# Attention scores from a query without zero halves: one 48-row matmul per head in place of one 128-row matmul per pair of heads

## The chip, the cores and the metric

The kernel runs on one core of one Trainium2 chip. The metric is the device time of one execution in microseconds (us), given as the median of several runs. TensorE (PE; its weight loads are shown apart as PEld), VectorE (DVE), ScalarE (ACT), GpSimd (POOL) and the DMA queue of SyncE (SP) work side by side and wait for one another through semaphores.

## What is computed

A gated linear attention over 4 batches, 8 heads, 768 tokens and 48 numbers per head, then two MLPs over the 3072 tokens:

```python
f = sigmoid(f_logit)
for t in range(768):
    state = f[:, :, t, :, None] * state + einsum('bhd,bhe->bhde', k[:, :, t], v[:, :, t])
    y[:, :, t] = einsum('bhd,bhde->bhe', q[:, :, t], state)
x = y.transpose(0, 2, 1, 3).reshape(3072, 384)
h = x @ moe_w_in;  x = (h * tanh(softplus(h))) @ moe_w_out          # 384 -> 2048 -> 384
out = (sigmoid(x @ moe2_w_gate) * (x @ moe2_w_val)) @ moe2_w_out    # 384 -> 1536 -> 384
```

The change is in the attention alone.

## The kernel before

The attention goes through 24 chunks of 128 tokens, six for each batch. The number of a chunk is `g`, its place in the batch `n`. The eight heads lie as four pairs: head `2a` of pair `a` on partitions 0 to 47, head `2a+1` on partitions 64 to 111. Partitions 48 to 63 and 112 to 127 are padding. Every engine runs its own hand-written list, software-pipelined over the chunks. For one step of the loop the lists are:

- DVE: `scans` of chunk n (running products of the gates, `prefix` L570 and backwards `suffix` L572), `mask` of n-1 (the scores times the causal mask into `probs`, L597), `decay` of n (`totals` L579, `rtotal` L581, the decayed query `qb` L583 and key `kb` L586), `x_low` of n-3 (L621), `carry` of n-2 (the state, L608 and L614, or a memset L606 at the end of a batch).
- ACT: `gates` of n (L398, L399), `k_rows` of n-2 (L420), `x_high` of n-4 (L431), `q_scaled` of n-1 (L410), `y_rows` of n-3 (L426).
- PE: `scores` of n-1 (L754, then transposes of the key L760), `features` of n-3 (L792), `values` of n-2 (L772 and L777, then the state's addition L783).
- SP's queue loads gates, keys, queries and values for later chunks (L257, L269), and then one 192 KB piece of the MLPs' weights for each chunk (L276, L279). Ahead of the key load it waits for the key transposes (L760), ahead of the value load for the state's addition (L783), and the weights are behind the value load.
- POOL splits each piece of weights into a high and a low part as it lands (L371, L373).

The scores of a pair are one matmul. Its weights are the 128 rows of the pair's keys, and its moving operand is `qt`, in which each head has its own 128 columns with zeros in the other head's rows. GpSimd writes the zeros once (L346); ScalarE writes the two halves of a pair with an operation each (L410), so eight a chunk. All data of the attention are 32-bit floats, and the trace shows two matmul records with a weight load each for a matmul of 32-bit floats (one for a transpose). The two banks of `s_ps` hold four heads each.

Of the kernel before, what the change touches and what calls it, by code (L numbers as in the profile page):

```python
# [20 lines left out]
ACT = mybir.ActivationFunctionType  # L21
F32 = mybir.dt.float32
# [3 lines left out]
P = 128  # L26
B, H, S, D = 4, 8, 768, 48
# [3 lines left out]
C = 128  # L31
NCH = S // C
PAIRS = H // 2
HALF = P // 2
# [38 lines left out]
def wait(eng, sem, value):  # L73

    if not isinstance(value, int) or value > 0:
        eng.wait_ge(sem, value)


def attention_mlp_mlp(nc, q, k, f, v, w_in, w_out1, w_gate, w_val, w_out2, out):
    with ExitStack() as ctx:  # L80
        def sem(name):
            return ctx.enter_context(nc.semaphore(name))
# [5 lines left out]
        def sb(name, shape, dt, at=None):  # L88
            size = 4
            for n in shape[1:]:  # L90
                size *= n
            size = (size + 31) // 32 * 32
            where = top[0] if at is None else at[0]
            t = nc.alloc_sbuf_tensor_at(name, shape, dt, offset=where)
            if at is None:
                top[0] += size
            else:
                at[0] += size
            return t
# [12 lines left out]
        at = [shared]  # L112
        xb = sb("xb", [P, 2, PAIRS, C], F32, at)
        kb = sb("kb", [P, 3, PAIRS, C], F32, at)
        vb = sb("vb", [P, 3, DM], F32, at)
        prefix = sb("prefix", [P, PAIRS, C], F32, at)
        suffix = sb("suffix", [P, PAIRS, C], F32, at)
        qt = sb("qt", [P, PAIRS, 2, C], F32, at)
        kt_sb = sb("kt_sb", [P, 2, PAIRS, P], F32, at)
        state = sb("state", [P, PAIRS, 2 * D], F32, at)  # L120
        first = sb("first", [P, PAIRS, C], F32, at)
# [5 lines left out]
        rtotal = sb("rtotal", [P, 2, PAIRS], F32, at)  # L127
        assert at[0] <= nc.sbuf_usable_end, at
        late = (SLOTS - LATE) * DM * 4
        at = [base + late]  # L130
        qb = sb("qb", [P, NCH, PAIRS, C], F32, at)
        assert at[0] <= base + SLOTS * DM * 4, at
        at = [base + SLOTS * DM * 4 + late]
        probs = sb("probs", [P, 2, H, C], F32, at)
# [7 lines left out]
        at = [shared]  # L142
# [5 lines left out]
        at = [at[0] - NSET * 4 * TILE * 4]  # L148
# [7 lines left out]
        s_ps = bank[0:2]  # L156
        y_ps = bank[2][:, 0:DM]
# [11 lines left out]
        pads_done = sem("pads_done")  # L169
# [8 lines left out]
        total_done, rtotal_done, qt_done, attention_over = sem("total_done"), sem("rtotal_done"), sem("qt_done"), sem("attention_over")  # L178
# [51 lines left out]
        def run_a(eng, lead, tail, step):  # L230
            run(eng, B, NCH, lead, tail, step)
# [111 lines left out]
        @block.gpsimd  # L343
        def _(pool):
            pool.memset(qb[:, :, :, :], 0.0).then_inc(pads_done, 1)
            pool.memset(qt[:, :, :, :], 0.0).then_inc(pads_done, 1)  # L346
            pool.memset(ident[:, :], 0.0).then_inc(const_done, 1)
            pool.memset(causal[:, :], 1.0).then_inc(const_done, 1)

            pool.memset(consts[:, 8:9], 0.0).then_inc(stored, 16)  # L350
            pool.wait_ge(const_done, 2)
            pool.affine_select(out=ident[:, :], in_=ident[:, :], compare_op=ALU.not_equal, fill=1.0, base=0,
                               pattern=[[-1, P]], channel_multiplier=1).then_inc(const_done, 1)

            pool.affine_select(out=causal[:, :], in_=causal[:, :], compare_op=ALU.is_ge, fill=0.0, base=0,
                               pattern=[[1, C]], channel_multiplier=-1).then_inc(const_done, 1)

            def split(unit, hi, lo):

                s = unit % STAGES  # L360
                pool.wait_ge(raw_in[s], 16 * (unit // STAGES + 1))
                pool.tensor_copy(hi, raw[:, s, :]).then_inc(w_hi_done, 1)  # L362
                pool.wait_ge(w_hi_done, unit + 1)
                pool.tensor_tensor(lo, raw[:, s, :], hi.bitcast(F32), ALU.subtract).then_inc(w_ready, 1)

            def split_unit(b, n):

                unit, s = b * NCH + n, n % STAGES
                hi, lo = whi[:, bass.ds(unit, 1), :].squeeze(1), wlo[:, bass.ds(unit, 1), :].squeeze(1)
                pool.wait_ge(raw_in[s], (b * (NCH // STAGES) + n // STAGES + 1) * 16)  # L370
                pool.tensor_copy(hi, raw[:, s, :]).then_inc(w_hi_done, 1)  # L371
                pool.wait_ge(w_hi_done, unit + 1)
                pool.tensor_tensor(lo, raw[:, s, :], hi.bitcast(F32), ALU.subtract).then_inc(w_ready, 1)  # L373

            run_a(pool, 0, 0, split_unit)
            pool.wait_ge(attention_over, 1)
            for unit in range(SLOTS - LATE, SLOTS):
                split(unit, whi[:, unit, :], wlo[:, unit, :])
            for n in range(3 * J2):

                if n < SLOTS:
                    pool.wait_ge(acc_done, (NPASS - 1) * J1 * TP + (n // 2) * TP + TP)
                    split(SLOTS + n, whi[:, n, :], wlo[:, n, :])
                else:

                    if n == SLOTS:
                        pool.wait_ge(acc_done, NPASS * J1 * TP)
                    split(SLOTS + n, whi2[:, n - SLOTS, :], wlo2[:, n - SLOTS, :])
# [3 lines left out]
        def _(act):  # L392
# [8 lines left out]
            def q_scaled(b, n):  # L401

                g = b * NCH + n
                act.wait_ge(rtotal_done, g + 1)
                act.wait_ge(qdec_done, g + 1)
                wait(act, scores_done, g)
                for a in range(PAIRS):
                    for par in range(2):
                        rows = slice(par * HALF, (par + 1) * HALF)
                        ins = act.activation(qt[rows, a, par, :], qb[rows, n % NCH, a, :], ACT.Copy, scale=rtotal[rows, n % 2, a:a + 1])  # L410
                    ins.then_inc(qt_done, 1)

            def k_rows(b, n):

# [18 lines left out]
            def attention(b, n):  # L433
                for lag, do in ((0, gates), (2, k_rows), (4, x_high), (1, q_scaled), (3, y_rows)):
                    if at := lag_a(b, n, lag):
                        do(*at)
# [104 lines left out]
        def _(dve):  # L541
# [14 lines left out]
            dve.memset(halves[HALF:P, 1:2], 1.0).then_inc(zeroed, 1)  # L556
            dve.memset(last[:, :, C - 1:C], 1.0).then_inc(zeroed, 1)
            dve.wait_ge(zeroed, ZEROED)
            dve.wait_ge(pads_done, 2)

            def flat(tile):
                return tile[:, :, :].rearrange("p a t -> p (a t)")
# [180 lines left out]
        def _(pe):  # L743
# [3 lines left out]
            def scores(b, n):  # L747

                g = b * NCH + n
                pe.wait_ge(kdec_done, g + 1)  # L750
                wait(pe, probs_done, 2 * g)
                for a in range(PAIRS):
                    pe.wait_ge(qt_done, PAIRS * g + a + 1)
                    mm = pe.matmul(s_ps[a // 2][:, (a % 2) * 2 * C:(a % 2 + 1) * 2 * C], kb[:, n % 3, a, :],  # L754
                                   qt[:, a, :, :].rearrange("p h t -> p (h t)"), start=True, stop=True)
                mm.then_inc(scores_done, 1)
                wait(pe, ktsb_done, b * (NCH - 1) + n)

                for a in range(PAIRS if n < NCH - 1 else 1):
                    mm = pe.transpose(kt_ps[:, a, :], kb[:, n % 3, a, :], ident[:, :])  # L760
                mm.then_inc(kt_done, 1)

            def values(b, n):

                g = b * NCH + n
                pe.wait_ge(state_done, 2 * g + 1)
                wait(pe, ysb_done, g)
                pe.wait_ge(probs_done, 2 * g + 2)
                pe.wait_ge(v_in[n % 3], (b * (NCH // 3) + n // 3 + 1) * 16)
                for a in range(PAIRS):  # L770
                    cols = slice(a * 2 * D, (a + 1) * 2 * D)
                    mm = pe.matmul(y_ps[:, cols], qb[:, n % NCH, a, :], state[:, a, :], start=True, stop=False)  # L772
                    if a == PAIRS - 1:
                        mm.then_inc(inter_done, 1)
                    for par in range(2):
                        hd = 2 * a + par
                        mm = pe.matmul(y_ps[:, hd * D:(hd + 1) * D], probs[:, n % 2, hd, :], vb[:, n % 3, hd * D:(hd + 1) * D],  # L777
                                       start=False, stop=(par == 1))
                mm.then_inc(y_done, 1)
                if n < NCH - 1:  # L780
                    pe.wait_ge(ktsb_done, b * (NCH - 1) + n + 1)
                for a in range(PAIRS if n < NCH - 1 else 1):
                    mm = pe.matmul(ds_ps[:, a, :], kt_sb[:, n % 2, a, :], vb[:, n % 3, a * 2 * D:(a + 1) * 2 * D], start=True, stop=True)  # L783
                mm.then_inc(ds_done, 1)
# [159 lines left out]
```

## Time and profile before

| | |
|---|---|
| median of 3 runs | 1089.43 us (1088.23 to 1091.15) |
| span of the profiled execution | 1088.3 us, 1.1 us under the median |
| attention | 0 to 190 us of the span |
| first MLP, second MLP | from 190 us, to the end |
| PE, DVE, ACT, POOL busy over the span | 94%, 62%, 53%, 13% |
| mean granted TensorE clock | 0.989 |

The profiled execution has its span as its own time; nothing outside of the first and the last instruction is listed. A row of the timeline gives start, duration, engine, line, operation and operands; "xN" counts merged instructions, and the bracket gives the idle time of that engine ahead of the row and what ended it. A matmul's duration holds its way through the array, so matmul rows overlap.

### The profile page before, as it was taken

Reading aid. Unit: us, or ns where it says so; the run is one execution under the profiler, and the core shown is the slowest. Engines: PE = TensorE matmul, PEld = TensorE weight load, DVE = VectorE, ACT = ScalarE, POOL = GpSimd, SP = SyncE. Lnnn points to the kernel's source line nnn. Section 1 sums busy time; section 2 is a strip of 40 time slices with the busy share of each in tenths; the row PEclk is TensorE's granted clock in tenths of the full one; section 3 lists DMA queues with packets and bytes.
Section 4 is the critical chain, followed back from the end, with each engine's and each line's share of the span. In section 5 each row is a group of like instructions: output and inputs, shape, how many; then the busy total and the mean of one; then the engine's idle time right before and its main releaser. Section 6 shows DMA issues by size and latency. Waiting matters only on the chain.

```text
span 1088.3 us, 14401 instructions
## 1 busy us (share of the span) xinstructions
PE 1023.6 (94%) x4765; PEld 826.9 (76%) x4765; DVE 671.0 (62%) x1035; ACT 571.5 (53%) x1067; POOL 137.2 (13%) x147
## 2 busy tenths in 40 slices
PE   4999998899999999988898789999999999999997
PEld 3777777688887888876676668888888888888885
DVE  7999997699998999989999942222222222222221
ACT  5677775688887888876767632221222112321222
POOL 2222222500000000004554440000000000000000
PEclk9999999899999999999999999999999999999999
DMA  5544441200000000001111110000000000100001
GB/s 145 147 139 137 130 145 53 58 1 1 1 1 1 1 0 0 0 1 44 44 37 36 44 37 1 1 1 1 30 29 0 0 0 0 58 1 1 1 1 58
DMA packets 35345, 37.58 MB, mean 35 GB/s; under 512 B 4064, under 2 KB 26080, under 8 KB 35296
## 3 DMA queue, kind: packets, MB, share of 16 engines
q1 hardware_dynamic: 35296, 36.98, 11.3%
q8 instruction: 25, 0.41, 0.2%
q14 instruction: 24, 0.20, 0.1%
HBM read 32.24 MB, written 4.72 MB: 34 GB/s over the span
## 4 chain that ended last, share of the span: by engine, by line
PE 66%; DVE 23%; issue 5%; ACT 4%; DVEq 1%; DMA 0%; SPq 0%; ACTq 0%
PE bank L834 21%; PE bank L836 21%; PE bank L835 20%; DVE sets L697 3%; DVE sets L702 3%; DVE sets L699 3%; DVE glo L706 3%; DVE sets L690 2%; DVE sets L689 2%; DVE prefix L570 2%; ACT qt L410 1%; DVE probs L597 1%; PE bank L777 1%; PE bank L754 1%; DVE state L614 1%
## 5 line engine op out<-in xcount | busy, mean ns | idle before, releaser
L834 PE MATMUL bank<-xhi,whi 128*128 (+1 forms) x720 | 286.4, 398 | 5.3 <-ACT prod L515 3.7
L836 PE MATMUL bank<-xhi,wlo 128*128 (+1 forms) x720 | 284.5, 395 | 0.0
L835 PE MATMUL bank<-xlo,whi 128*128 (+1 forms) x720 | 282.7, 393 | 0.0
L734 DVE TENSOR_TENSOR prod<-prod,bank 128x512 f32<-128x512 f32 x72 | 49.5, 688 | 293.7 <-PE bank L836 292.7
L834 PE MATMUL bank<-ghi,whi 128*128 128x512 f32 x504 | 201.9, 401 | 29.0 <-DVE glo L706 28.8
L836 PE MATMUL bank<-ghi,wlo 128*128 128x512 f32 x504 | 199.0, 395 | 0.0
L835 PE MATMUL bank<-glo,whi 128*128 128x512 f32 x504 | 198.3, 393 | 0.0
L834 PEld LDWEIGHTS bank<-xhi,whi 128*128 128x128 f32 x720 | 136.4, 189 | 35.5 <-issue 4.4
L836 PEld LDWEIGHTS bank<-xhi,wlo 128*128 128x128 f32 x720 | 136.4, 189 | 32.2
L835 PEld LDWEIGHTS bank<-xlo,whi 128*128 128x128 f32 x720 | 136.6, 190 | 30.9
L515 ACT ACTIVATE prod<-bank 128x512 f32<-128x512 f32 x72 | 43.1, 598 | 189.6 <-PE bank L836 189.5
L834 PEld LDWEIGHTS bank<-ghi,whi 128*128 128x128 f32 x504 | 95.3, 189 | 59.0 <-issue 31.8
L520 ACT ACTIVATE ghi<-prod 128x512 fp32r<-128x512 f32 x72 | 45.5, 632 | 155.3 <-DVE prod L734 155.3
L836 PEld LDWEIGHTS bank<-ghi,wlo 128*128 128x128 f32 x504 | 95.5, 189 | 22.6
L835 PEld LDWEIGHTS bank<-glo,whi 128*128 128x128 f32 x504 | 95.4, 189 | 20.0
L489 ACT ACTIVATE ghi<-sets 128x512 fp32r<-128x512 f32 x96 | 60.8, 634 | 78.5 <-DVE sets L702 78.5
L410 ACT ACTIVATE qt<-qb,rtotal 64x128 f32<-64x128 f32 x192 | 76.6, 399 | 22.5 <-DVE rtotal L581 14.9
L754 PE MATMUL bank<-qt,kb 128*128 128x256 f32 x192 | 65.6, 440 | 23.3 <-ACT qt L410 16.2
L362 POOL CAST whi<-raw 128x384 fp32r<-128x384 f32 x44 | 37.5, 852 | 371.1 <-PE bank L836 357.1
L702 DVE SCALAR_TENSOR_TENSOR sets<-sets 128x512 f32<-128x512 f32 x96 | 75.4, 785 | 11.6 <-DVE sets L699 2.0
L736 DVE TENSOR_TENSOR glo<-prod,ghi 128x512 fp32r<-128x512 f32 x72 | 49.8, 692 | 50.7 <-ACT ghi L520 50.7
L699 DVE SCALAR_TENSOR_TENSOR sets<-sets 128x512 f32<-128x512 f32 x96 | 71.9, 749 | 12.4 <-ACT sets L484 12.3
(75 smaller groups left out, 1269.9 us busy)
## 6 DMA issues: line engine op xcount, KB each, us to landing
raw<-w_out_dram SPq DMA_DIRECT2D x28, 192.0 KB, 2.4
xb<-f_dram SPq DMA_DIRECT2D x48, 96.0 KB, 2.4
kb<-k_dram SPq DMA_DIRECT2D x48, 96.0 KB, 2.2
qb<-q_dram SPq DMA_DIRECT2D x48, 96.0 KB, 2.2
vb<-v_dram SPq DMA_DIRECT2D x24, 192.0 KB, 2.4
out_dram<-rows_out SPq DMA_DIRECT2D x18, 256.0 KB, 2.1
raw<-w_in_dram SPq DMA_DIRECT2D x16, 192.0 KB, 2.7
raw<-w_gate_dram SPq DMA_DIRECT2D x12, 192.0 KB, 2.5
```

What stands on the lines that cost most here:

```text
L410: ins = act.activation(qt[rows, a, par, :], qb[rows, n % NCH, a, :], ACT.Copy, scale=rtotal[rows, n % 2, a:a + 1])
L489: act.activation(ghi[:, i % 2], sets[:, i % NSET, 2], ACT.Copy).then_inc(ghi_done, 1)
L515: act.activation(prod[:, i % NSET], h_ps[0][:, :], ACT.Sigmoid).then_inc(sig_done, 1)
L520: act.activation(ghi[:, i % 2], prod[:, i % NSET], ACT.Copy).then_inc(phi_done, 1)
L699: dve.scalar_tensor_tensor(st[:, 3], st[:, 0], 1.0, st[:, 3], ALU.add, ALU.mult).then_inc(b_done, 1)
L702: dve.scalar_tensor_tensor(st[:, 2], st[:, 1], SEED_A * SEED_A / 2, st[:, 3], ALU.mult, ALU.mult).then_inc(g_done, 1)
L734: dve.tensor_tensor(prod[:, i % NSET], prod[:, i % NSET], h_ps[1][:, :], ALU.mult).then_inc(p_done, 1)
L736: dve.tensor_tensor(glo[:, i % 2], prod[:, i % NSET], ghi[:, i % 2].bitcast(F32), ALU.subtract).then_inc(p_ready, 1)
L754: mm = pe.matmul(s_ps[a // 2][:, (a % 2) * 2 * C:(a % 2 + 1) * 2 * C], kb[:, n % 3, a, :], qt[:, a, :, :].rearrange("p h t -> p (h t)"), s ...
L834: pe.matmul(ps, hi, xh, start=first, stop=False)
L835: pe.matmul(ps, hi, xl, start=False, stop=False)
L836: return pe.matmul(ps, lo, xh, start=False, stop=last)
```

## The change

`qt` loses its zero half: it is 128x4x128, written by four ScalarE operations over all 128 partitions in place of eight over 64. The memset of its zeros goes. The scores of a pair become two matmuls, one for each head, over 48 rows of the keys and of `qt` (partitions 0 to 47 or 64 to 111). Even heads go to one bank of `s_ps`, odd heads to the other, so `values` looks up `probs` in the new order.

```diff
-        qt = sb("qt", [P, PAIRS, 2, C], F32, at)
+        qt = sb("qt", [P, PAIRS, C], F32, at)
...
-            pool.memset(qt[:, :, :, :], 0.0).then_inc(pads_done, 1)
...
                 for a in range(PAIRS):
-                    for par in range(2):
-                        rows = slice(par * HALF, (par + 1) * HALF)
-                        ins = act.activation(qt[rows, a, par, :], qb[rows, n % NCH, a, :], ACT.Copy, scale=rtotal[rows, n % 2, a:a + 1])
-                    ins.then_inc(qt_done, 1)
+                    act.activation(qt[:, a, :], qb[:, n % NCH, a, :], ACT.Copy, scale=rtotal[:, n % 2, a:a + 1]).then_inc(qt_done, 1)
...
-            dve.wait_ge(pads_done, 2)
+            dve.wait_ge(pads_done, 1)
...
                 for a in range(PAIRS):
                     pe.wait_ge(qt_done, PAIRS * g + a + 1)
-                    mm = pe.matmul(s_ps[a // 2][:, (a % 2) * 2 * C:(a % 2 + 1) * 2 * C], kb[:, n % 3, a, :],
-                                   qt[:, a, :, :].rearrange("p h t -> p (h t)"), start=True, stop=True)
+                    for par in range(2):
+                        rows = slice(par * HALF, par * HALF + D)
+                        mm = pe.matmul(s_ps[par][:, a * C:(a + 1) * C], kb[rows, n % 3, a, :], qt[rows, a, :], start=True, stop=True)
...
-                        mm = pe.matmul(y_ps[:, hd * D:(hd + 1) * D], probs[:, n % 2, hd, :], vb[:, n % 3, hd * D:(hd + 1) * D],
+                        mm = pe.matmul(y_ps[:, hd * D:(hd + 1) * D], probs[:, n % 2, par * PAIRS + a, :], vb[:, n % 3, hd * D:(hd + 1) * D],
                                        start=False, stop=(par == 1))
```

On TensorE's queue one step of the attention stood so before the change, from the state's addition of one chunk to the values of another (chunk 2's scores):

```order
L783 MATMUL bank<-vb,kt_sb 128x96 x4
L754 MATMUL bank<-qt,kb 128x256 x4
L760 MATMUL bank<-ident,kb 128x128 x4
L792 MATMUL bank<-ident,y_sb 128x128 x3
L772 MATMUL bank<-state,qb 128x96
L777 MATMUL bank<-vb,probs 128x48 x2
```

The same place with the change, whose lines from the scores on have numbers two or three lower:

```order
L780 MATMUL bank<-vb,kt_sb 128x96 x4
L752 MATMUL bank<-qt,kb 128x128 x8
L757 MATMUL bank<-ident,kb 128x128 x4
L789 MATMUL bank<-ident,y_sb 128x128 x3
L769 MATMUL bank<-state,qb 128x96
L774 MATMUL bank<-vb,probs 128x48 x2
```

Only the scores differ: eight matmuls of 128 columns stand where four of 256 columns stood.

On ScalarE's queue one step of the attention before the change, from the gates to the rows of y:

```order
L398 ACTIVATE gate<-xb 128x4x127
L399 ACTIVATE first<-xb 128x4
L420 ACTIVATE kt_sb<-bank 128x512
L431 ACTIVATE xhi<-bank 128x3x128
L410 ACTIVATE qt<-qb,rtotal 64x128 x8
L426 ACTIVATE y_sb<-bank 128x384
```

And with the change:

```order
L397 ACTIVATE gate<-xb 128x4x127
L398 ACTIVATE first<-xb 128x4
L416 ACTIVATE kt_sb<-bank 128x512
L427 ACTIVATE xhi<-bank 128x3x128
L407 ACTIVATE qt<-qb,rtotal 128x128 x4
L422 ACTIVATE y_sb<-bank 128x384
```

Four pieces of 128 partitions stand where eight of 64 stood; the order around them is the same, as it is on DVE and SP.

## Rows read from the trace of the kernel before

**Rows 1.** Windows, 80 to 110 us: length, busy of PE, PEld, DVE, ACT, POOL, clock, DMA.

```profile
80.00:110.00 30.00, 28.21 (x193) 22.79 (x192) 28.54 (x53) 22.19 (x55) 8.09 (x10) 1.00 0.47 137
```

**Rows 2.** Groups by line, 0 to 180 us: the scaled query and the scores.

```profile
L410 ACT ACTIVATE qt<-qb,rtotal 64x128 f32<-64x128 f32 x192 | 76.6, 399 | 22.5 <-DVE rtotal L581 14.9 <-issue 2.9 <-DVE qb L583 1.8
L754 PE MATMUL bank<-qt,kb 128*128 128x256 f32 x192 | 65.6, 440 | 23.3 <-ACT qt L410 16.2
```

**Rows 3.** DVE's waits, 0 to 192 us: total, times, longest.

```profile
DVE probs L597 <- PE bank L754: 5.4, 6, 2.0
...
DVE state L614 <- PE bank L783: 3.6, 5, 0.9
```

**Rows 4.** Timeline of one step in the loop, 92 to 100 us.

```profile
92.08 1.23 DVE L570 TENSOR_TENSOR_SCAN prefix<-gate,first 128x512 f32<-128x512 f32 x1 [0.23 <-DVE state L614]
...
95.91 0.66 DVE L583 TENSOR_TENSOR qb<-qb,prefix 128x512 f32<-128x512 f32 x1
...
96.65 3.31 ACT L410 ACTIVATE qt<-qb,rtotal 64x128 f32<-64x128 f32 x8 [1.09 <-DVE rtotal L581]
...
97.53 2.35 PE L754 MATMUL bank<-qt,kb 128*128 128x256 f32 x6
...
99.09 1.23 DVE L570 TENSOR_TENSOR_SCAN prefix<-gate,first 128x512 f32<-128x512 f32 x1 [0.22 <-DVE state L614]
```

**Rows 5.** Timeline of PE behind it, 99 to 107 us.

```profile
100.56 0.60 PE L760 MATMUL bank<-ident,kb 128*128 128x128 f32 x4
...
104.66 2.37 PE L754 MATMUL bank<-qt,kb 128*128 128x256 f32 x6 [0.30 <-ACT qt L410]
```

**Rows 6.** Timeline at 25 to 27 us, where scores had their operands waiting.

```profile
25.14 1.10 PE L783 MATMUL bank<-vb,kt_sb 128*128 128x96 f32 x8
...
26.07 2.11 PE L754 MATMUL bank<-qt,kb 128*128 128x256 f32 x8
...
26.34 0.73 DVE L614 TENSOR_TENSOR state<-state,bank 64x192 f32<-64x192 f32 x2 [0.85 <-PE bank L783]
```

**Rows 7.** Timeline of the first two chunks' scores and masks.

```profile
11.11 3.75 PE L754 MATMUL bank<-qt,kb 128*128 128x256 f32 x8 [11.11 <-ACT qt L410]
...
14.90 1.29 DVE L597 TENSOR_TENSOR probs<-bank,causal 128x512 f32<-128x512 f32 x2 [1.99 <-PE bank L754]
...
18.29 3.67 PE L754 MATMUL bank<-qt,kb 128*128 128x256 f32 x8 [2.58 <-ACT qt L410]
...
22.00 1.29 DVE L597 TENSOR_TENSOR probs<-bank,causal 128x512 f32<-128x512 f32 x2 [1.90 <-PE bank L754]
```

**Rows 8.** Windows of PE, 20 to 22 us: length, busy, clock, DMA share, GB/s.

```profile
20.00:22.00 2.00, 2.00 (x7) 0.50 0.38 109
```

**Rows 9.** Timeline of the attention's end, 175 to 191 us.

```profile
175.79 3.32 ACT L410 ACTIVATE qt<-qb,rtotal 64x128 f32<-64x128 f32 x8 [1.52 <-DVE rtotal L581]
...
177.17 2.70 PE L754 MATMUL bank<-qt,kb 128*128 128x256 f32 x8
...
179.49 0.14 PEld L760 LDWEIGHTS bank<-ident,kb 128*128 128x128 f32 x1
...
179.97 1.29 DVE L597 TENSOR_TENSOR probs<-bank,causal 128x512 f32<-128x512 f32 x2 [0.87 <-PE bank L754]
...
183.96 0.74 DVE L614 TENSOR_TENSOR state<-state,bank 64x192 f32<-64x192 f32 x2 [0.85 <-PE bank L783]
...
190.35 0.80 PE L834 MATMUL bank<-xhi,whi 128*128 128x512 f32 x1 [1.60 <-DVE consts L682]
```

**Rows 10.** Timeline of POOL's splits beside DVE, at 45 and 122 us.

```profile
45.03 0.99 POOL L373 TENSOR_TENSOR wlo<-raw,whi 128x384 f32 x1 [0.16 <-POOL whi L371]
...
45.09 1.48 DVE L583 TENSOR_TENSOR qb<-qb,prefix 128x512 f32<-128x512 f32 x1
...
121.60 0.99 POOL L371 CAST whi<-raw 128x384 f32 x1 [4.20 <-DMA raw<-w_out_dram]
...
122.21 1.46 DVE L572 TENSOR_TENSOR_SCAN suffix<-gate,last 128x512 f32<-128x512 f32 x1
```

## The prediction

> **What bounds the kernel now.** I read the windows first, to see which engine is full where the change lies. In the middle of the attention DVE is busy 28.54 of 30 us and PE 28.21 [rows 1]: two engines look full. The timeline of one step tells them apart. DVE begins a step at 92.08 and the next at 99.09 [rows 4], so a step takes 7.01 us, and DVE stands still 0.23 us in it, for its own state update. PE begins scores at 97.53 and again at 104.66 [rows 4, 5], 7.13 us, but its scores take from 97.53 to the key transposes at 100.56, 3.03 us, because they wait for ScalarE: eight pieces in 3.31 us. Where the pieces were ready beforehand, the same eight matmul records took 2.11 us from the first start to the last end [rows 6]; the last of them hangs over its successor by some 0.4 us [rows 2], so they hold PE for 1.71 us, 0.214 each. PE's full look is thus stretched by a wait, and DVE sets the pace.
>
> So the useful view is DVE's waits for PE. It waited 5.4 us for scores in 6 cases and 3.6 us for the state's product in 5 [rows 3]. Its short waits for its own state update (0.22 us, rows 4) don't depend on the change. Nothing that the change can reach is more than those 9.0 us, beside the chain behind DVE's last step and the port that DVE shares with POOL. The MLPs, from 190.35 us to the end [rows 9], are the same instructions; I shift them and count nothing.
>
> **The change part by part.**
>
> *ScalarE.* The pieces halve in number. A piece takes 0.399 us on 64 partitions [rows 2] and starts 0.415 after the last one (3.31 for eight, rows 4). For 128 partitions with the same 128 columns there is no row; the bounds are 0.40 (partitions work side by side) and 0.80 (twice the data at the old price). I take 0.41, since each partition's share is the same, so 1.66 us a chunk in place of 3.31. At the upper bound nothing would be gained and nothing lost.
>
> *TensorE.* A score matmul of 256 columns had two records of 0.214 us. Now there are twice as many records with half the columns each, 16 a chunk, and 16 weight loads. The moving part is the same: 16 x 0.107 = 1.71 us. The load could now be the longer part. In the state's addition eight records of 96 columns with a load each took 1.10 us from start to end [rows 6]; less some 0.27 of overhang that is 0.12 each at most, for 0.080 of columns, so a load of 128 columns takes at most 0.12 and the matmul hides in it. 16 x 0.107 to 16 x 0.12 gives 1.71 to 1.9 us. I take 1.8, the same array work as before. That holds if a load can hide behind a matmul when only half of the rows are used, which no row shows. The bounds: both heads of a pair fully side by side, 0.86; nothing hidden, 16 x 0.214 = 3.4. Entering and leaving the half-height form may cost a wait for the array to run empty, at most an overhang (0.2 to 0.4) each; I take 0.2 twice.
>
> So a warm block takes PE some 2.2 us in place of 3.03, and all that follows it in PE's order (transposes, values, the state's addition) comes 0.8 us earlier against DVE. In a plain step DVE gains nothing.
>
> The Trainium skill (TensorEngine Tiling (Array Packing), Key Properties) says that changing the tiling mode drains TensorE, and that different tiles can load and multiply in parallel. By the first alone the block costs a little more, as taken; by the second it would be nearer to 0.86, which is the first rival. No run here shows either.
>
> *Start.* Chunk 0's scores ran at half clock: eight records in 3.75 us, about 0.43 each [rows 7], twice the warm 0.214; the granted clock at 20 to 22 us, in chunk 1's scores, is 0.50, the 1.2 GHz level [rows 8], after PE had stood 2.58 us ahead of them. At half clock the array work is 8 x 0.427 = 3.4 us before, and 16 x 0.213 = 3.4 us after. PE and ACT were equally late there, so halving ACT only brings forward the start, by one piece: 0.4 us at each of the two chunks. DVE's 1.99 and 1.90 us fall to some 1.6 and 1.5. Term: 0.8 us (bounds: -6 if nothing is hidden at half clock, +3.9 if all of both waits goes).
>
> *Between batches.* At the end of a batch DVE has no state update and arrives early. Of the 5.4 us, 1.99, 1.90 and 0.87 are start and end [rows 7, 9]; 0.66 is left for three batch ends. Of the 3.6, 0.85 and 0.85 are at 26.34 and 183.96 [rows 6, 9]; 1.94 is left, three waits of up to 0.75. With PE 0.8 us earlier (the longest is 0.75) both vanish. Term: 2.6 us (bounds 0 and 2.6). The 0.85 at 26.34 stays: PE is behind there from its cold start.
>
> *End.* The last scores start at 177.17, as soon as the key is decayed, and the next instruction's load comes at 179.49, 2.3 us later, paced by ScalarE's pieces from 175.79 to 179.11 [rows 9]. With 1.8 us of work it comes at 179.0. From there the chain is PE's values, DVE's state, PE's last values, to the first MLP's matmul. Term: 0.4 us (bounds 0 and 0.9).
>
> *The zeros' memset* is 0.95 us of POOL beside DVE's and ACT's own first work. Term: 0.
>
> *POOL's splits.* The weights' load stands on SP behind a wait for the state's product, so it lands some 0.8 us earlier in DVE's step. POOL and DVE can stop each other: POOL's split at 45.03 to 46.02 stretched DVE's product to 1.48 us, which takes 0.66 undisturbed [rows 4], and one that came at 121.60, while the first scan of a step ran, went with a second scan of 1.46, where a scan takes 1.23 [rows 4, 10]. The Trainium skill (SBUF — State Buffer, "SBUF: two separate sides") calls the pair of ports that DVE and GpSimd share an exclusive lock, held for the whole instruction; these rows agree. Late splits (five steps, 0.2 to 0.8 us, some 2.5 in all by my reading of the step lengths) would be relieved, while usual ones move from the second scan, where they cost about 0.1, to the first, where they cost some 0.25: 20 x 0.15 = 3 us if all moved. Term: 0 (bounds -3 and +2.5).
>
> Sum: 0.8 + 2.6 + 0.4 + 0 = 3.8 us. Against the profiled execution's 1088.3 us that is 1084.5; the median lies 1.1 above that execution, so 1085.6, 0.35% under 1089.43.
>
> **The rivals.**
>
> *Two heads side by side.* If loads and matmuls of the two half-arrays run in parallel, the block takes 0.86 to 1.3 us warm and 1.7 to 2.6 at half clock. Then both start waits go (3.9) and the end gives 0.9: 3.9 + 2.6 + 0.9 = 7.4 us, 1082.0. For it: the heads use separate rows and separate banks. Against: the two records of one head come one behind the other, so only every other pair can overlap, and the load is as long as the matmul. Chance 0.2.
>
> *Loads are not hidden.* If a load can't run beside a matmul in the half-height form, the block takes 3.4 to 3.8 us and PE's cycle 7.13 - 3.03 + 3.4 to 3.8 = 7.5 to 7.9 us, over DVE's 7.01. It decides from a block of about 2.9 us on (7.01 less the 4.1 that PE needs from 100.56 to 104.66). Twenty steps at 0.5 to 0.9 us are 10 to 18, and the two cold starts add 3 each: 1105 to 1113. Against: with full height, loads are hidden [rows 6]. Chance 0.1. Half of it (only the second record's load in the open: block 2.6, cold 5.1) costs 2 to 3 us at the start, gains nothing in the middle and gives 1092; chance 0.08.
>
> *The port takes it back.* The earlier splits fall into the first scan in most steps and cost up to 3 us: 1088.6, within the noise. For it: rows 10 show the price. Chance 0.18.
>
> *The clock.* PE's idle time in a step gathers in one gap of some 0.8 us in place of four shorter ones. If the clock fell to the lower level in the steps, PE's 6 us of work would be 12 and the kernel some 100 us slower. Against: the fall seen followed 2.58 us of standing still. Chance 0.02.
>
> **How the numbers follow.** The forecast has 0.42. It gives 1085.6, with its own range 1083 to 1088. A difference of 0.3%, 3.3 us, is about what a measurement of this kernel can tell from none. Faster: the first rival whole and two thirds of the forecast, 0.5 with a little of the port falling the good way. Same: the port, a third of the forecast, a part of the half-hidden case, 0.35. Slower: the rest, 0.15. The range reaches from the first rival's lower half, 1081.5, to the half-hidden case, 1091.5, and leaves out unhidden loads and the clock, 0.12, and a little below.
>
> **What the profile would show.** Right: the scaled query in 96 pieces of some 0.4 us; the score block in a warm step some 2.2 us from its first matmul to the key transposes; DVE's waits for scores near 4 us, all at the start and the end; no waits for the state's product at the batch ends; DVE's step still 7.0 us. First rival: the block near 1.5 us and no waits for scores at the start. Unhidden loads: PE never waiting, DVE waiting for scores in each step. The port: second scans of 1.46 us in most steps, and the attention's end moved by less than DVE's waits fell. I would be wrong altogether if a 128-partition piece took twice as long, or if the clock fell.

## The result, and the profile after

Four runs of the changed kernel took 1107.1, 1121.3, 1133.9 and 1138.9 us; four of the kernel before, on the same chip, 1088.2 to 1091.2, median 1089.8. The changed kernel is slower by 2.2% (ratio 1.022, 95% interval 1.016 to 1.029). That ratio leaves out the two slowest of its four runs as disturbed, but their scatter is the effect itself, so it understates the loss: the median of all four is 1127.6 us. The profiled execution is one of the slower ones, 1133.9 us with a span of 1132.0.

The page's slices, of 28 us each, show where it went. The digits are tenths; PEclk is the granted clock.

```profile
PE   5997999979999999999889879999999999999997
...
DVE  7889676459999899998999972122222222122221
...
PEclk9789555579999999999999988999999999999999
```

TensorE's clock is at its lower level, 1.2 GHz, in slices 5 to 8 and in part of slices 2, 3 and 9; nearly all of that lies in the attention. The windows of the attention give it by 10 us (length, PE's busy time and instructions, clock, DMA share, GB/s):

```profile
130.00:140.00 10.00, 10.00 (x55) 0.50 0.33 98
...
190.00:200.00 10.00, 10.00 (x55) 0.50 0.13 39
```

The clock is at 0.50 in three stretches of the attention: from 40 to 64 us, from 81 to 85 us, and from about 112 us to its end at 231. In the last one PE is busy nearly all of the time (9.36 to 10.00 of each 10 us). The column reads 1.00 up to 40 us, but the first scores already take 2.08 us there (at 10.84), the time of the lower level, and PE's matmuls reach the durations of the upper level only at about 30 us. The timeline shows the price of one step at either level:

```profile
33.14 1.16 PE L752 MATMUL bank<-qt,kb 48*128 48x128 f32 x16
34.23 0.66 PE L757 MATMUL bank<-ident,kb 128*128 128x128 f32 x4
...
40.30 2.08 PE L752 MATMUL bank<-qt,kb 48*128 48x128 f32 x16 [1.54 <-ACT qt L407]
...
68.51 1.22 DVE L566 TENSOR_TENSOR_SCAN prefix<-gate,first 128x512 f32<-128x512 f32 x1 [0.22 <-DVE state L602]
...
75.52 1.23 DVE L566 TENSOR_TENSOR_SCAN prefix<-gate,first 128x512 f32<-128x512 f32 x1 [0.22 <-DVE state L610]
...
119.75 0.73 DVE L610 TENSOR_TENSOR state<-state,bank 64x192 f32<-64x192 f32 x2 [2.07 <-PE bank L780]
120.70 1.23 DVE L566 TENSOR_TENSOR_SCAN prefix<-gate,first 128x512 f32<-128x512 f32 x1 [0.22 <-DVE state L610]
...
131.63 1.23 DVE L566 TENSOR_TENSOR_SCAN prefix<-gate,first 128x512 f32<-128x512 f32 x1 [0.68 <-DVE state L610]
...
231.09 0.80 PE L831 MATMUL bank<-xhi,whi 128*128 128x512 f32 x1 [1.60 <-DVE consts L678]
```

At the upper level the score block is 1.16 us from its first start to its last end, and a step of DVE is 7.01 us, as before [rows 4]. At the lower level the block is 2.08 us and a step 10.9 us here (10.3 on average over the four from 120.7 to 161.9), because PE needs all of it. The first MLP starts at 231.09 us, 40.7 us later than before [rows 9]; that is some 12 steps at 3.3 us more. The other 3 us of the span lie in the MLPs and were not looked into.

DVE's waits for PE, 0 to 260 us, answer to [rows 3]. Most of them were for scores; now they are for the state's product (L610, before 3.6 us) and for the reading of the state (L604, before 1.1 us).

```profile
DVE state L610 <- PE bank L780: 26.6, 13, 2.1
DVE state L604 <- PE bank L769: 14.5, 13, 3.1
```

### The profile page after: what moved, and what is told of

Read it like the earlier page. It is cut to its first block, busy times and chain, and to the rows that moved or that the text cites. A ratio compares the mean times of both kernels' runs of the same rounds, so it can differ in the third digit from the quotient of the medians.

```text
span 1132.0 us, 14688 instructions
## 1 busy us (share of the span) xinstructions
PE 1069.8 (95%) x4957; PEld 892.7 (79%) x4957; DVE 673.4 (59%) x1035; ACT 525.3 (46%) x971; POOL 141.6 (13%) x146
## 3 DMA queue, kind: packets, MB, share of 16 engines
q1 hardware_dynamic: 35296, 36.98, 10.9%
## 4 chain that ended last, share of the span: by engine, by line
PE 74%; DVE 19%; issue 4%; ACT 2%; DVEq 0%; DMA 0%; SPq 0%; ACTq 0%
PE bank L831 21%; PE bank L833 20%; PE bank L832 20%; PE bank L774 4%; DVE sets L693 3%; DVE sets L698 3%; PE bank L752 3%; DVE sets L695 3%; PE bank L769 3%; DVE glo L702 2%; PE bank L780 2%; DVE sets L686 2%; DVE sets L685 2%; PE bank L757 1%; PE bank L789 1%
## 5 line engine op out<-in xcount | busy, mean ns | idle before, releaser
L774 PE MATMUL bank<-vb,probs 128*128 128x48 f32 x384 | 79.7, 348 | 0.0
L774 PEld LDWEIGHTS bank<-vb,probs 128*128 128x128 f32 x384 | 77.9, 282 | 0.0
```

## The experiments

Two theories were set against each other. **Theory A**: score matmuls at half height no longer keep TensorE's clock up. **Theory B**: the four short pieces gather PE's idle time into one gap in a step (1.54 us ahead of the block at 40.30, at which the clock fell), and the gap lets the clock fall. They don't exclude each other: one is about what brings the clock down, the other about what keeps it down. Times are medians; each ratio is to the kernel before, on the same chip.

**Full height.** The matmuls alone go back to all rows.

```diff
-                        rows = slice(par * HALF, par * HALF + D)
-                        mm = pe.matmul(s_ps[par][:, a * C:(a + 1) * C], kb[rows, n % 3, a, :], qt[rows, a, :], start=True, stop=True)
+                        mm = pe.matmul(s_ps[par][:, a * C:(a + 1) * C], kb[:, n % 3, a, :], qt[:, a, :], start=True, stop=True)
```

> The changed kernel, but each of its eight score matmuls runs over all 128 rows, so both heads of a pair are summed in each score: the attention's values are not the reference's. Four ScalarE pieces and sixteen 128-column records stay as changed. Theory A (the half-height score records, which run side by side in about 1.1 us warm, no longer keep TensorE's clock up): the clock stays at its upper level through the attention, the mean granted clock is 0.98 or more, the score block takes about 1.8 us warm, and the time is 1083 to 1090 us. Theory B (four short pieces leave TensorE one long gap in a step, and the gap lets the clock fall, whatever the height): the clock falls as in the changed kernel, 1105 to 1140 us.

1088.5 us (1085.4 to 1091.2), ratio 0.9975 (0.9961 to 0.9989). The windows (length, PE, PEld, DVE, ACT, POOL, clock, DMA), the timeline and DVE's waits:

```profile
80.00:110.00 30.00, 26.45 (x216) 25.98 (x217) 28.79 (x50) 13.91 (x41) 9.10 (x8) 0.94 0.45 131
110.00:140.00 30.00, 26.08 (x228) 25.45 (x228) 28.06 (x51) 12.77 (x36) 10.39 (x8) 1.00 0.50 145
```

```profile
39.03 2.05 PE L751 MATMUL bank<-qt,kb 128*128 128x128 f32 x16 [1.35 <-ACT qt L407]
40.92 0.60 PE L756 MATMUL bank<-ident,kb 128*128 128x128 f32 x4
...
95.68 3.68 PE L751 MATMUL bank<-qt,kb 128*128 128x128 f32 x16 [1.16 <-ACT qt L407]
...
99.19 0.61 PE L756 MATMUL bank<-ident,kb 128*128 128x128 f32 x4
```

```profile
DVE probs L593 <- PE bank L751: 4.2, 3, 1.4
...
DVE state L610 <- PE bank L779: 1.7, 2, 0.9
```

The clock is up for nearly the whole attention. It passes the gap of 1.35 us ahead of 39.03 without a fall, and one of 1.49 us ahead of 60.42. But it doesn't stay up throughout: behind the gap of 1.16 us ahead of 95.68 it falls to 0.50 (0.94 over those 30 us), and comes back about 3.5 us later, as that block of scores ends; behind a gap of 1.44 us at 173.61 it does the same. The changed kernel falls after the same kind of gap, and then stays down for 24 and for over 100 us, and only once for 3.5. So theory B is right for the fall and theory A for what follows it. At the upper level the block takes 1.9 us (39.03 to 40.92), 0.12 a record, close to the 1.8 expected; the 3.5 us at 95.68 are those of the lower level.

**Eight pieces.** Half-height matmuls, old pace.

```diff
-                    act.activation(qt[:, a, :], qb[:, n % NCH, a, :], ACT.Copy, scale=rtotal[:, n % 2, a:a + 1]).then_inc(qt_done, 1)
+                    for par in range(2):
+                        rows = slice(par * HALF, (par + 1) * HALF)
+                        ins = act.activation(qt[rows, a, :], qb[rows, n % NCH, a, :], ACT.Copy, scale=rtotal[rows, n % 2, a:a + 1])
+                    ins.then_inc(qt_done, 1)
```

> The changed kernel with its half-height matmuls, but the scaled query is again written in eight ScalarE pieces of 64 partitions, so the scores are paced over about 3.3 us as before the change. Theory A: the clock falls nevertheless, 1105 to 1140 us. Theory B: the gap is split as before the change, the clock stays up, about 1087 to 1091 us.

1153.3 us (1151.0 to 1154.3), ratio 1.057 (1.055 to 1.059).

```profile
43.98 0.49 PE L755 MATMUL bank<-qt,kb 48*128 48x128 f32 x4 [1.68 <-ACT qt L409]
```

```profile
50.00:80.00 30.00, 30.00 (x161) 28.82 (x160) 21.36 (x36) 16.51 (x41) 4.92 (x6) 0.50 0.36 104
...
140.00:170.00 30.00, 30.00 (x159) 28.82 (x160) 18.70 (x31) 14.16 (x35) 4.21 (x5) 0.50 0.31 90
```

At the old pace the clock falls just the same, at 46.5 us, and stays down until 200. The old pace didn't take the gap away: the half-height pieces are done sooner than ScalarE delivers, and ahead of the fall PE stood 1.68 us, then three times 0.34 between the pieces. So this run doesn't speak against the gap as what starts a fall. From 50 to 200 us PE stands still nowhere, and the clock stays down: no gap is needed to keep it there.

**Even heads, then odd heads.** Neighbours in the queue on the same rows.

```diff
-                for a in range(PAIRS):
-                    pe.wait_ge(qt_done, PAIRS * g + a + 1)
-                    for par in range(2):
-                        rows = slice(par * HALF, par * HALF + D)
+                for par in range(2):
+                    rows = slice(par * HALF, par * HALF + D)
+                    for a in range(PAIRS):
+                        if par == 0:
+                            pe.wait_ge(qt_done, PAIRS * g + a + 1)
```

> The changed kernel, but the four even heads' scores go first and the four odd heads' after them, so neighbours in the queue use the same rows and can't run side by side. If it is the short block (array work done in half the time) that costs the clock, the block takes about 1.7 to 2 us warm and the clock stays up: 1083 to 1092 us. If it is the height itself (half of the rows at work), the clock falls: 1105 to 1140 us. If a load can't hide behind a matmul on the same rows, the block takes 3.4 us or more.

1185.7 us (1184.1 to 1186.9), ratio 1.086 (1.084 to 1.089), the slowest so far, while its windows claim a full clock:

```profile
80.00:110.00 30.00, 30.00 (x146) 28.82 (x145) 17.69 (x29) 8.31 (x22) 3.59 (x5) 1.00 0.30 88
```

```profile
95.50 3.09 PE L753 MATMUL bank<-qt,kb 48*128 48x128 f32 x16
...
100.45 0.98 PE L775 MATMUL bank<-vb,probs 128*128 128x48 f32 x4
```

Durations decide against that column. Four value matmul records take 0.98 us here, 0.57 in the full-height kernel and 0.98 in the changed kernel where its clock reads 0.50. The clock was at its lower level from the start and never rose in the attention, and a level that never changed shows as 1.00. Every one of the 384 score records takes at least 0.417 us; with two fillers (below) the same records take 0.272 at the median. The block is 3.0 us, not far from the 3.5 that the kernel before had at the lower level (11.11 to 14.66); the clock rose there and not here. So it is not the shortness of the block either: the height is left.

**Fillers, full and half height.** Matmuls without use behind the scores, into a bank that nothing reads then.

```diff
+                for a in range(PAIRS):
+                    pe.matmul(bank[6][:, 0:2 * C], kb[:, n % 3, a, :], kb[:, n % 3, 0:2, :].rearrange("p a t -> p (a t)"), start=True, stop=True)
```

> The changed kernel plus four full-height matmuls of 256 columns a chunk (keys times keys, into a bank that nothing reads in the attention), straight after the scores: 1.7 us of dense work warm. Both theories expect the clock to stay up, since the dense work is back and the gap is filled. Then the rest of the forecast shows: with a block of 1.1 us plus 1.7 us, 1084 to 1089 us. If the clock falls even so, the extra work makes it worse: over 1120 us.

In the half-height version the two operands are `kb[0:HALF, ...]`, nothing else differs.

> The kernel with four fillers a chunk, but the fillers run over the upper 64 rows only: the same number of instructions and columns, half of the rows. Theory A1 (TensorE's clock is kept up by work on all rows; half-height work does little for it): the clock falls or never rises, and with 1.7 us more work a chunk at the upper level, 3.4 at the lower, the time is 1120 to 1230 us. Theory A2 (what counts is how long matmuls stream, at any height): the clock stays up as with full-height fillers, 1088 to 1094 us.

Full height: 1091.6 us, ratio 0.9996 (0.998 to 1.001), nine runs from 1089.6 to 1094.5 and one of 1122.1. Half height: 1241.4 us, ratio 1.136 (1.133 to 1.139). The timeline with the full-height fillers, and then the one with the half-height fillers:

```profile
12.88 3.78 PE L755 MATMUL bank<-kb 128*128 128x256 f32 x8
...
18.59 1.27 PE L752 MATMUL bank<-qt,kb 48*128 48x128 f32 x16 [1.07 <-ACT qt L407]
...
92.95 1.99 PE L755 MATMUL bank<-kb 128*128 128x256 f32 x8
```

```profile
12.84 3.62 PE L755 MATMUL bank<-kb 64*128 64x256 f32 x8
...
18.57 2.08 PE L752 MATMUL bank<-qt,kb 48*128 48x128 f32 x16 [1.07 <-ACT qt L407]
...
99.24 2.08 PE L752 MATMUL bank<-qt,kb 48*128 48x128 f32 x16
```

The same instructions and columns, with 64 rows in place of 128, decide between 1092 and 1241 us. The two executions are alike up to the first fillers: both run them at the lower level from about 12.9 us, and both have a gap of 1.07 us behind the first chunk. Only then do they part: with 128 rows the second block takes 1.27 us, with 64 rows 2.08, and so it stays. All 384 score records of the second kernel take 0.417 us or more, the duration of the lower level. In the first one PE never stands still for as long as 1 us from 20 to 190 us, and its clock doesn't fall there.

**Smaller doses**, two fillers and one (`range(2)` and `range(1)`).

> The changed kernel plus two full-height fillers of 256 columns a chunk instead of four: 0.85 us of dense work warm. If this is enough for the clock, TensorE has slack again and DVE's waits in the middle of the attention vanish: 1085 to 1089 us. If not, some runs fall: scattered between 1089 and 1140 us.

> The changed kernel plus one full-height filler of 256 columns a chunk (0.43 us warm). Theory A expects a graded effect: the clock falls in part of the runs, with a median between the kernel with two fillers and the changed kernel, 1090 to 1130 us. If it is the long gap and not the dense work that counts, one filler of 0.43 us leaves the gap nearly as it is, and the time is that of the changed kernel.

Two: 1089.9 us (1086.6 to 1100.5), ratio 0.9987 (0.9966 to 1.0007). One: 1108.3 us (1098.7 to 1123.6), ratio 1.011 (1.004 to 1.018). PE's windows with one filler:

```profile
90.00:100.00 10.00, 7.51 (x78) 1.00 0.43 125
...
130.00:140.00 10.00, 10.00 (x53) 0.50 0.28 75
...
160.00:170.00 10.00, 9.41 (x87) 1.00 0.44 136
```

The effect is graded, as theory A has it: no filler 1128 us, one 1108, two 1090, four 1092. With one the clock falls and comes back in turns: four falls in the attention of the profiled execution lasted 14, 7, 17 and 3.5 us, and a fifth, at 187 us, lasted past its end. With two there were three, of 3.5 us each, as in the full-height kernel.

**Full height in one bank.** The full-height kernel with the old layout of the scores in the banks; `values` looks up `probs` in the old order again (not shown).

```diff
-                        mm = pe.matmul(s_ps[par][:, a * C:(a + 1) * C], kb[:, n % 3, a, :], qt[:, a, :], start=True, stop=True)
+                        mm = pe.matmul(s_ps[a // 2][:, (2 * (a % 2) + par) * C:(2 * (a % 2) + par + 1) * C], kb[:, n % 3, a, :], qt[:, a, :], start=True, stop=True)
```

> As the full-height kernel (each score sums both heads of a pair, so the attention's values are not the reference's), but each pair's two matmuls go to the same bank, as before the change. There the sixteen records took 3.3 us warm, 0.21 each, where I had reckoned 0.11 to 0.12. If the change of bank from matmul to matmul costs it, the block now takes 1.8 us and DVE's waits at the start shrink, 1083 to 1087 us. If not, the block stays at 3.3 us and the time at 1088 us.

1087.9 us (1084.9 to 1093.2), ratio 0.9958 (0.9935 to 0.9981).

```profile
98.59 2.05 PE L751 MATMUL bank<-qt,kb 128*128 128x128 f32 x16 [0.60 <-ACT qt L407]
```

The block takes 1.9 us (to the key transposes at 100.47), 0.12 a record, as in the full-height kernel where that is at the upper level (39.03 to 40.92). So the layout in the banks costs nothing here. The expectation took the block at 95.68 for a warm one; it was the one that ran at the lower level. The times of the two full-height kernels don't differ beyond their intervals either.

**Fillers in the idle time.** Matmuls of constants ahead of the wait for the key, where PE stands still.

```diff
+            def dense(cols):
+                pe.matmul(bank[6][:, 0:cols], ident[:, :], causal[:, :].unsqueeze(1).to_broadcast([P, cols // C, C]), start=True, stop=True)
...
                 g = b * NCH + n
+                dense(4 * C)
+                dense(2 * C)
                 pe.wait_ge(kdec_done, g + 1)
```

The first of the two kernels has the 512 columns alone, the second both.

> The changed kernel plus one full-height matmul of constants with 512 columns (0.85 us warm) a chunk, put at the head of the scores, where TensorE stands still for 1.3 to 1.5 us waiting for the key and the query. The dose is that of two fillers, but it lies in idle time. If dense full-height work is what the clock wants, and its place doesn't matter: 1086 to 1090 us, clock 0.98. If place matters, because work in the gap also removes the gap, it does better than two fillers behind the scores (a median of 1089.9): 1084 to 1087 us.

> As the last, with a second matmul of constants with 256 columns at the same place (1.28 us warm in all, three quarters of the four fillers). The clock should now stay up in every run: 1084 to 1088 us with little scatter. If 1.28 us no longer fits into the idle time, DVE waits for TensorE again and the time is 1088 to 1092 us.

512: 1090.2 us (1085.5 to 1098.0), ratio 0.9995 (0.9972 to 1.0018). 768: 1089.2 us (1084.7 to 1093.3), ratio 0.9972 (0.9957 to 0.9987). The second beats both kernels, by 0.3% over the one before. Its clock still falls at times; in the profiled execution once, behind a gap of 1.51 us, from 148 to 158 us. Its waits from 0 to 195 us, its groups of DVE from 0 to 180, and one step:

```profile
DVE state L610 <- PE bank L786: 3.1, 3, 1.4
...
DVE probs L593 <- PE bank L758: 1.8, 2, 1.1
```

```profile
L568 DVE TENSOR_TENSOR_SCAN suffix<-gate,last 128x512 f32<-128x512 f32 x24 | 36.3, 1514 | 0.0
L566 DVE TENSOR_TENSOR_SCAN prefix<-gate,first 128x512 f32<-128x512 f32 x24 | 31.5, 1313 | 6.5 <-DVE state L610 4.8 <-ACT first L398 1.0 <-DVE state L602 0.7
```

```profile
95.36 1.44 POOL L370 CAST whi<-raw 128x384 f32 x1 [5.73 <-DMA raw<-w_in_dram]
...
96.43 1.46 DVE L568 TENSOR_TENSOR_SCAN suffix<-gate,last 128x512 f32<-128x512 f32 x1
97.04 1.64 POOL L372 TENSOR_TENSOR wlo<-raw,whi 128x384 f32 x1 [0.23 <-POOL whi L370]
```

**The two ends.** Three `dense(4 * C)` before the first scores and two before the wait for `attention_over`; once on top of the last kernel, once in the kernel before.

> The same plus matmuls of constants at the two ends of the attention: three of 512 columns before the first scores and two between the last features and the first MLP. The lower clock at the first scores and over the first 6 us of the MLP (nine matmuls of 0.63 us in place of 0.40) should go. I expect 3 us from the MLP's start and 0 to 2 from the first scores: 1080 to 1085 us. If the clock falls at the MLP's start all the same, it is the time of the last kernel.

> The kernel before the change with the same five matmuls at the two ends of its attention and nothing else. What the ends alone are worth: 3 us from the MLP's start and up to 1 us at the first scores, 1086 to 1089 us where the kernel before has 1091 to 1092 on these chips.

1089.5 us, ratio 0.9991 (0.9971 to 1.0010), and 1092.8 us, ratio 1.0006 (0.9990 to 1.0021): nothing gained. The timeline of the second shows where the gain goes; the last line is the same place in the kernel before.

```profile
191.46 1.98 PE L748 MATMUL bank<-causal,ident 128*128 128x512 f32 x4 [0.51 <-issue]
...
192.88 0.80 PE L840 MATMUL bank<-xhi,whi 128*128 128x512 f32 x1
193.52 0.39 PE L841 MATMUL bank<-xlo,whi 128*128 128x512 f32 x1
...
208.58 0.77 PE L840 MATMUL bank<-ghi,whi 128*128 128x512 f32 x1 [5.67 <-DVE glo L706]
```

```profile
206.66 0.70 PE L834 MATMUL bank<-ghi,whi 128*128 128x512 f32 x1 [4.70 <-DVE glo L706]
```

The MLP's matmuls now run at the upper level from the second on (0.39 us each, where the kernel before has 0.63), but PE then waits 5.67 us for DVE in place of 4.70. Counted from ScalarE's last work of the attention (190.99 here, 188.79 before), PE goes on there after 17.6 us in place of 17.9, so 0.3 us is left of the 3 us expected. At the attention's start the constants did bring the upper level: in the first kernel the first block took 1.16 us (at 12.68). But PE then stood still for 1.93 us, and the clock fell at 18 us for 10 us.

## Why the prediction was wrong

**The step that failed is the rival "The clock"**, to which I gave 0.02. Two things in it were wrong.

The gap was too small. I reckoned with 0.8 us of standing still in a step and set it against the 2.58 us of the one fall that I had seen. That 0.8 came from a block of 2.2 us. The block takes 1.1, so PE has 4.1 + 1.1 = 5.2 us of work in a step of 7.01 and stands still for 1.8. The falls at 40, 81 and 112 us came at gaps of 1.54, 1.39 and 2.23 us. In all fourteen profiled executions each fall in the attention came in or close behind a gap of 1.1 us or more, and the two executions that lack such gaps from 20 to 190 us while their clock is up (the kernel before, and four full-height fillers) have no fall there. Not each such gap brings one: the changed kernel passed gaps of 1.39 and 1.70 us ahead of 96.03 and 103.22.

What follows a fall was taken to be the same at any height of the matmuls; my rows had no half-height matmul. With the scores at full height the clock was back after about 3.5 us: in the kernel before (at 19 us), three times in the full-height kernel and three times in its version with the old layout in the banks. Once it took 7 us, at 17 us in the kernel before with matmuls at its ends. With half-height scores and no filler it was down for 24, 3.5 and over 100 us (the changed kernel), for 154 us (eight pieces), or from the start for the whole attention (even heads first, and half-height fillers). It does come back there at times, at 30, 64 and 85 us in the changed kernel, and no run shows why just then.

I had priced a fall at some 100 us for the whole attention. That fits: the kernel with even heads first, down for its whole attention, is 94 us above the kernel before. The changed kernel spent some two thirds of its attention there in the profiled execution, and its four times of 1107 to 1139 us fit an extent that varies from run to run; only one of them has a trace.

What it is about height that counts is shown only so far. It isn't the length of the block, nor the number of columns, nor, once the clock is down, any standing still. Nor is it the number of products other than zero: in the kernel before each column of the scores' moving operand has one head's 48 rows and zeros in the other's, as many products as with the change, and its clock came back. Whether the rows at work count, or the array's being divided, was not tried. That a gap starts a fall is read from the traces; no run changed the gap alone.

The Trainium skill (TensorE: Matmul & The Clock Gate, "The two states you'll see") has the lower level for an idle and the upper one for a busy TensorE. By that rule the changed kernel would hold the upper level from 130 to 200 us, where PE reads 10.00 of 10.00 us busy; it holds 0.50. The measurement decides: busy time, as the profile counts it, isn't enough to bring the upper level back.

**ScalarE's pieces**: right in kind, too dear. 0.39 us each for 128 partitions and 1.28 us for four, against 1.66 forecast.

**The score block**: mis-sized. At the upper level it takes 1.1 us to the key transposes (33.14 to 34.23), against 2.2 with the drains; at the lower level 2.0, against 3.4. The block before was a little larger than I read it: I took 0.4 us off for the overhang, but the row behind it starts at 28.02, so it held PE for 1.95 us (from 26.07 [rows 6]) and not for 1.71.

```profile
28.02 0.60 PE L760 MATMUL bank<-ident,kb 128*128 128x128 f32 x4
```

The first rival had this part, and its 1082 us needed the clock. The Trainium skill (TensorEngine Tiling (Array Packing), Key Properties) has different tiles loading and multiplying in parallel, and here the trace agrees: 16 records in 1.1 us when heads alternate at the upper level; at the lower level 2.0 alternating against 3.0 in the order that puts neighbours on the same rows. A wait for the array to run empty is at most 0.1 us behind the block: the transposes start 0.07 us before its last record ends (34.23 against 34.30), in the full-height kernel 0.16 us before (40.92 against 41.08). That is less than the 0.2 taken.

**DVE's step and its waits**: right where the clock holds. The step stays at 7.01 us. In the full-height kernel all waits between batches are gone, the term of 2.6 us; 4.2 + 1.7 us are left of 5.4 + 3.6, all at the start and the end, as forecast (some 4 and 1.7). The two start waits fell by 0.5 us each; the one for scores at the end grew from 0.87 to 1.37, since the clock was down there. Its gain is 0.25%, and that of the one-bank version 0.42%, around the 0.35% of my sum. So the sum was sound for a kernel whose clock comes back, with a block of 1.9 us as I had reckoned it; the changed kernel has neither.

**The port**: right in kind, and real where PE is furthest ahead. In the full-height kernel the five DVE groups that it can touch (both scans, totals, query, key) sum to 100.2 us to 180 us, before to 100.0. With 768 columns of fillers in the idle time they sum to 105.0, 5 us more: 9 more in the scans (67.8 against 58.7), 4 less in the rest. That is more than the 3 us by which that kernel gains. That the port is what stretches them is read from steps such as the one at 95 us above; no run took POOL's splits away.

**The range** left the clock out, as a case of 0.02. A change of the form in which the densest matmuls run, on an engine that reads 94% busy, should have had a tail of its own.

## What to carry to other kernels

Before halving the rows of a matmul, look at what else PE does in that stretch. If the rest are short matmuls behind their weight loads, the dense full-height ones may be what brings its clock back after a gap, and saving PE's work there costs more than it brings: here 0.9 us of PE's work was saved in a step at the upper level (1.95 to 1.1) and 3.3 us lost in every step at the lower one. Work saved on an engine that waits anyway also makes its gaps longer, and each fall here came in or behind a gap. If the change has other merits, give PE dense full-height work in its idle time and find the dose by trial, since one filler too few is as bad as none in some runs (up to 1123.6 us with one, from 1107.1 with none).

Before a duration is read as the cost of a form, look at the clock of that very stretch: 3.5 us for sixteen full-height records at 95.68 looked like the price of two banks, and was the price of the lower level.

A gain in a stretch that another engine paces is worth only that engine's waits. Here these were 9.0 us, and only a third of them went.

## What the runs showed of the hardware

A granted clock of 1.00 can mean that no change was recorded. The kernel with even heads first ran its whole attention at the lower level under a column of 1.00; the durations of a matmul that no edit touched (0.98 against 0.57 us for four) told it. The changed kernel reads 1.00 up to 40 us in the same way.

Full-height matmuls of 128 columns took 0.12 us a record at the upper level, whether pairs of them alternated between two banks or stayed in one (1.9 us for sixteen). Half-height ones on alternating rows and banks took 0.07 (1.1 us).

The clock fell in or behind gaps of 1.1 to 3.1 us in PE's work, though not at each of them, and how soon it came back went with the height of the matmuls: 3.5 to 7 us with the scores at full height, up to 154 us at half height.

The kernel before isn't safe from the clock either. One of its 19 runs beside the first four experiments took 1119.8 us, at a mean granted clock of 0.885; the others took 1089.9 to 1094.9 at 0.983 to 0.992. And in the profiled execution with the five matmuls at its ends its clock fell behind a gap of 1.73 us, at 85 us, and was back about 3.5 us later.
